# Retention and two gated MLP layers on one core: another order of loads, slots and banks at the start and in a span's first quad

## What was changed

The decay table is loaded in three parts: the first two blocks of q's decay, then the small columns and the causal mask behind unit 1's q and k, then the other two blocks. The first weights are loaded ahead of unit 6's q, and the second weights right behind unit 7. ScalarE scales one k tile per unit instead of three ahead. One more matmul of zeros stands between the scores of units 0 and 1. GpSimd scales the q of unit u ahead of the k of unit u - 1 in spans 1 and 2. The operand of p3 is summed and split by VectorE in spans 1 and 2, by GpSimd in span 0 alone. In a span's first quad p4 takes bank 2, once u2 has read it, and the third sum and h22 go to slots A21 and H21. Layer 2's first weights are rounded on ScalarE ahead of the tail's later items, and the sums and splits of x in layer 2 move two items later.

```diff
@@ -42,7 +42,7 @@
-S1, U2, U3, H22, A22, A11, H21, A21, H12, A12 = range(10)
+S1, U2, U3, A22, A11, H21, A21, H12, A12 = 0, 1, 2, 4, 5, 6, 7, 8, 9
 X11, X12, X21, X22, SUM2 = 0, 2, 4, 6, 8
@@ -77,13 +77,11 @@
-SUMS_LATE = {3: [("s3", 0), ("s3", 1)], 4: [("s2", 0), ("s1", 0)], 5: [("s4", 0)], 6: [("s2", 1), ("s1", 1)], 7: [("s4", 1)]}
-HIGHS_LATE = {0: [("p1", 0), ("p1", 1)], 1: [("p2", 0), ("p2", 1)], 4: [("p7", 0), ("p7", 1)], 5: [("p4", 0), ("p6", 0)],
-              6: [("p5", 0), ("p3", 0)], 7: [("p4", 1), ("p6", 1)], 8: [("p5", 1), ("p3", 1)]}
-LOWS_LATE = {1: [("p1", 0), ("p1", 1)], 2: [("p2", 0), ("p2", 1)], 4: [("p7", 0)], 5: [("p7", 1), ("p4", 0)], 6: [("p6", 0)],
-             7: [("p5", 0), ("p3", 0)], 8: [("p6", 1)], 9: [("p5", 1), ("p4", 1), ("p3", 1)]}
-
-MADE_LATE = [2, 3, 9, 10]
+SUMS_LATE = {5: [("s3", 0), ("s3", 1)], 6: [("s2", 0), ("s1", 0)], 7: [("s4", 0)], 8: [("s2", 1), ("s1", 1)], 9: [("s4", 1)]}
+HIGHS_LATE = {2: [("p1", 0), ("p1", 1)], 3: [("p2", 0), ("p2", 1)], 6: [("p7", 0), ("p7", 1)], 7: [("p4", 0), ("p6", 0)],
+              8: [("p5", 0), ("p3", 0)], 9: [("p4", 1), ("p6", 1)], 10: [("p5", 1), ("p3", 1)]}
+LOWS_LATE = {3: [("p1", 0), ("p1", 1)], 4: [("p2", 0), ("p2", 1)], 6: [("p7", 0)], 7: [("p7", 1), ("p4", 0)], 8: [("p6", 0)],
+             9: [("p5", 0), ("p3", 0)], 10: [("p6", 1), ("p5", 1)], 11: [("p4", 1), ("p3", 1)]}
 FIRST_ROOM = 7
@@ -156,13 +154,13 @@
         def quad_banks(s, q):
-            order = ((0, 3, 2, 1), (0, 3, 1, 2), (0, 2, 3, 1), (0, 1, 2, 3))[q if q < 1 else (q - 1) % 3 + 1]
+            order = ((0, 2, 3, 1), (0, 1, 2, 3), (0, 3, 1, 2))[q % 3]
             return [up_banks(s)[i] for i in order]
...
             if q == 0:
-                return (bank_1[:, :], work[:, H22, :], bank_4[:, :], bank_3[:, :])[k]
+                return (bank_1[:, :], work[:, H21, :], bank_2[:, :], bank_3[:, :])[k]
             if q == QUADS - 1:
@@ -211,7 +209,8 @@
-        table_first, table_in, zeroed, halves = sem("table_first"), sem("table_in"), sem("zeroed"), sem("halves")
+        table_first, table_in, table_rest = sem("table_first"), sem("table_in"), sem("table_rest")
+        zeroed, halves = sem("zeroed"), sem("halves")
         q_in_first, k_in_first = [sem(f"q_in_first{i}") for i in range(8)], [sem(f"k_in_first{i}") for i in range(8)]
@@ -326,27 +325,31 @@
-            sp.dma_start(tb[:, 0:P], table[:, 0:P]).then_inc(table_first, 16)
+            small = slice(KT * P, TABLE_WIDTH)
+            sp.dma_start(tb[:, 0:2 * P], table[:, 0:2 * P]).then_inc(table_first, 16)
             load_q(0)
             load_k(0)
-            sp.dma_start(tb[:, P:TABLE_WIDTH], table[:, P:TABLE_WIDTH]).then_inc(table_in, 16)
             load_q(1)
             load_k(1)
+            sp.dma_start(tb[:, small], table[:, small]).then_inc(table_in, 16)
             load_v(0)
             load_kn(0)
+            sp.dma_start(tb[:, 2 * P:KT * P], table[:, 2 * P:KT * P]).then_inc(table_rest, 16)
             for u in range(2, AHEAD):
...
                 load_kn(u - 1)
-            load_weights(0)
+                if u == 5:
+                    load_weights(0)
             load_v(AHEAD - 1)
             load_kn(AHEAD - 1)
+            load_weights(1)
             load_wd(0, 0)
...
                     n = QUADS * s + q + 1
-                    if n < QUADS * SPANS and not (q == 0 and s >= PAIRS):
+                    if n < QUADS * SPANS and not (q == 0 and (s == 0 or s >= PAIRS)):
                         load_weights(n)
@@ -486,17 +489,17 @@
                         pe.wait_ge(xlo_done, NS * s + LOW_PLACE[name, 1] + 1)
-                    if name in ("p7", "p4"):
+                    if name == "p7":
                         to = bank_4
                     if name == "p6" and s < PAIRS:
+                        y_taken(AHEAD * (s + 1) - 1 - (s == 0))
+                    if name == "p5" and s < PAIRS:
                         state_taken(AHEAD * (s + 1) - 1 - (s == 0))
-                    if name == "p5" and s < PAIRS:
-                        y_taken(AHEAD * (s + 1) - 1 - (s == 0))
                 elif name == "p1":
...
                     if q == 1:
-                        pe.wait_ge(u2_done, n)
+                        pe.wait_ge(u3_done, n)
                     else:
@@ -506,7 +509,10 @@
                 if name == "p4":
-                    pe.wait_ge(u3_done, n + 1)
+                    if q == 0:
+                        pe.wait_ge(u2_done, n + 1)
+                    else:
+                        pe.wait_ge(u3_done, n + 1)
                 if name == "p3":
@@ -516,7 +522,7 @@
                             pe.wait_ge(t_in[n % 2][kt], 16 * (place_loaded(n) + 1))
-                    opens = kt == 0 and (name in ("p1", "p6", "p5") or (q == 0 and name == "p7"))
+                    opens = kt == 0 and (name in ("p1", "p6", "p5") or (q == 0 and name in ("p7", "p4")))
                     nc.tensor.matmul(to[:, :], w[:, kt, 0, i, :], x_hi[:, i, kt, :], start=opens, stop=False,
@@ -558,11 +564,15 @@
-            pe.wait_ge(zeroed, 1)
-            for _ in range(WARM_UP):
-                nc.tensor.matmul(banks[7][:, :], state[:, 0, 0, :], state[:, 0, :, :].rearrange("p b t -> p (b t)"),
-                                 start=True, stop=True)
+            def warm_up(count):
+                for _ in range(count):
+                    nc.tensor.matmul(banks[7][:, :], state[:, 1, 0, :], state[:, 1, :, :].rearrange("p b t -> p (b t)"),
+                                     start=True, stop=True)
+
+            pe.wait_ge(zeroed, 2)
+            warm_up(WARM_UP)
             scores(0)
+            warm_up(1)
             scores(1)
@@ -666,6 +676,12 @@
+            def x3_sum(s, kt):
+                dve.wait_ge(x_copied, COPIES * s + 2 + kt + 1)
+                dve.wait_ge(summed, NSUM * s + SUM_PLACE["s2", kt] + 1)
+                nc.vector.tensor_tensor(work[:, X12 + kt, :], work[:, X12 + kt, :], work[:, SUM2 + kt, :],
+                                        ALU.subtract).then_inc(x3_summed, 1)
+
             def x2_sum(s, which, kt):
@@ -714,6 +730,8 @@
                     split_low(s, "p4", kt)
+                    if s:
+                        x3_sum(s, kt)
                     split_low(s, "p6", kt)
@@ -721,15 +739,21 @@
                     x_sum(s, "s1", kt)
-                    if s == 0:
-                        update_state(AHEAD - 2)
+                    if s:
+                        x3_sum(s, kt)
                     split_low(s, "p6", kt)
...
                     split_low(s, "p5", kt)
+                    if s == 0:
+                        update_state(AHEAD - 2)
                     split_low(s, "p4", kt)
+                    if s:
+                        split_low(s, "p3", 0)
                     for item in lows:
                         gate_low(s - 1, *item)
+                    if s:
+                        split_low(s, "p3", 1)
@@ -782,17 +806,23 @@
                     dve.wait_ge(u2_done, n + 1)
-                    dve.wait_ge(x3lo_done, 2 * s + 1)
-                bank, other = (quad_banks(s, q)[3], U2) if q == 0 else (quad_banks(s, q)[1], S1)
-                nc.vector.tensor_tensor(work[:, U3, :], bank[:, :], work[:, other, :], ALU.add).then_inc(u3_done, 1)
+                    if s:
+                        dve.wait_ge(rows1_out[3], 16 * s)
+                        dve.wait_ge(xlo_done, NS * s + LOW_PLACE["p4", 1] + 1)
+                    nc.vector.tensor_tensor(work[:, A21, :], quad_banks(s, q)[3][:, :], work[:, U2, :],
+                                            ALU.add).then_inc(u3_done, 1)
+                else:
+                    nc.vector.tensor_tensor(work[:, U3, :], quad_banks(s, q)[1][:, :], work[:, S1, :],
+                                            ALU.add).then_inc(u3_done, 1)
...
                 dve.wait_ge(u3_done, n + 1)
-                if q == 0:
-                    dve.wait_ge(x3lo_done, 2 * (s + 1))
-                nc.vector.tensor_tensor(hidden(s, q, 1), quad_banks(s, q)[2][:, :], work[:, U3, :],
+                if q == 0 and s:
+                    dve.wait_ge(rows1_out[2], 16 * s)
+                    dve.wait_ge(xlo_done, NS * s + LOW_PLACE["p4", 0] + 1)
+                nc.vector.tensor_tensor(hidden(s, q, 1), quad_banks(s, q)[2][:, :], work[:, U3 if q else A21, :],
                                         ALU.add).then_inc(h22_done, 1)
@@ -800,8 +830,8 @@
                     dve.wait_ge(rows1_out[2], 16 * s)
-                bank, other = (quad_banks(s, q)[3], U2) if q == 0 else (quad_banks(s, q)[1], S1)
-                nc.vector.tensor_tensor(hidden(s, q, 2), bank[:, :], work[:, other, :], ALU.add).then_inc(h21_done, 1)
+                nc.vector.tensor_tensor(hidden(s, q, 2), quad_banks(s, q)[1][:, :], work[:, S1 if q else A21, :],
+                                        ALU.add).then_inc(h21_done, 1)
@@ -835,17 +865,20 @@
                     gate(s, q, 0)
+                    gate_low(s, 1, q)
```

(88 more changed lines are left out.)

## The computation

```python
for t in range(S):                       # B, H, S, D = 4, 8, 768, 64
    state = gamma * state + outer(k[t], v[t])
    y[t] = scale * q[t] @ state
x = y as (B * S, 512)
h = x @ w_in                             # 3072 x 512 by 512 x 2048
x = (h * cos(h)) @ w_out                 # 2048 x 512
h = x @ w2_in
g = where(h >= 1, h, where(h <= -1, 0, (h + 1) ** 2 / 4))
out = g @ w2_out
```

## Where the time went without the edit

| what | value |
|---|---|
| time, median of 3 runs | 1102.44 us (1101.61 to 1102.63) |
| profiled execution, its own time | 1101.37 us |
| span of the profiled execution | 1099.6 us |
| granted TensorE clock, mean | 0.995 |
| PE busy | 1077.3 us, 98% |
| DVE busy | 681.1 us, 62% |
| ACT busy | 517.9 us, 47% |
| POOL busy | 242.2 us, 22% |
| PE share of the chain of waits | 86% |
| PE's waits on other engines: for q_sb by POOL, for g_lo by DVE | 4.2 us in 9, 4.4 us in 7 |

### Its profile

How to read it: one execution, slowest core, us unless ns; L and a number is a source line. 1 busy time by engine, 2 the same in 40 slices (tenths; PEclk the granted TensorE clock), 3 DMA queues, 4 the chain that set the end, 5 groups by cost and what they waited for, 6 DMA issues and landing times.

```text
span 1099.6 us, 14473 instructions
## 1 busy us (share of the span) xinstructions
PE 1077.3 (98%) x5572; PEld 888.7 (81%) x5572; DVE 681.1 (62%) x1021; ACT 517.9 (47%) x846; POOL 242.2 (22%) x278
## 2 busy tenths in 40 slices
PE   7899999999999999999998999999999999999998
PEld 5788888778888888888886888888888888888887
DVE  4777674566666545666658666656666646666632
ACT  5687763236656423666654454443323343323332
POOL 3977722330000122000116577500000000000000
PEclk8999999999999999999999999999999999999999
DMA  9355554424223442323252544550333350423111
GB/s 339 127 208 210 193 195 148 144 77 162 99 113 134 153 135 86 135 107 133 87 182 87 211 172 172 180 212 11 121 119 134 134 182 1 148 99 128 67 39 39
DMA packets 44452, 149.12 MB, mean 136 GB/s; under 512 B 4704, under 2 KB 4832, under 8 KB 42336
## 3 DMA queue, kind: packets, MB, share of 16 engines
q1 hardware_dynamic: 44384, 148.20, 37.8%
HBM read 106.24 MB, written 41.94 MB: 135 GB/s over the span
## 4 chain that ended last, share of the span: by engine, by line
PE 86%; DVE 4%; DMA 3%; POOL 3%; ACT 2%; SPq 1%; issue 1%; DVEq 0%; ACTq 0%; POOLq 0%
PE bank L520 13%; PE bank L524 13%; PE bank L522 13%; PE bank L554 8%; PE bank L555 8%; PE bank L553 8%; PE bank L549 7%; PE bank L550 6%; PE bank L551 6%; DMA kn_sb<-in_k_n 2%; PE bank L429 2%; POOL q_sb L1140 1%; DVE g_lo L769 1%; POOL kn_sb L1148 1%; DVE x_lo L702 1%; PE bank L456 1%
## 5 line engine op out<-in xcount | busy, mean ns | idle before, releaser
L520 PE MATMUL bank<-x_hi,tw 128*128 128x512 f32 x672 | 262.4, 390 | 3.8 <-DVE work L795 2.3
L524 PE MATMUL bank<-x_hi,tw 128*128 128x512 f32 x672 | 262.2, 390 | 0.0
L522 PE MATMUL bank<-x_lo,tw 128*128 128x512 f32 x672 | 262.0, 390 | 0.0
L549 PE MATMUL bank<-g_hi,wd_hi 128*128 128x512 f32 x384 | 152.7, 398 | 4.4 <-DVE g_lo L769 4.4
L520 PEld LDWEIGHTS bank<-x_hi,tw 128*128 128x128 f32 x672 | 126.6, 188 | 31.5 <-issue 4.9
L550 PE MATMUL bank<-g_lo,wd_hi 128*128 128x512 f32 x384 | 149.7, 390 | 0.0
L551 PE MATMUL bank<-g_hi,wd_lo 128*128 128x512 f32 x384 | 149.6, 390 | 0.0
L553 PE MATMUL bank<-wd_hi,g_hi 128*128 128x512 f32 x384 | 149.4, 389 | 0.0
L554 PE MATMUL bank<-wd_lo,g_hi 128*128 128x512 f32 x384 | 149.4, 389 | 0.0
L555 PE MATMUL bank<-wd_hi,g_lo 128*128 128x512 f32 x384 | 149.4, 389 | 0.0
L524 PEld LDWEIGHTS bank<-x_hi,tw 128*128 128x128 f32 x672 | 126.5, 188 | 26.4
(11 more groups left out here) (94 smaller groups left out, 1409.9 us busy)
## 6 DMA issues: line engine op xcount, KB each, us to landing
tw<-t_scratch SPq DMA_DIRECT2D x64, 896.0 KB, 6.4
t_scratch<-tw SPq DMA_DIRECT2D x16, 1792.0 KB, 7.5
work<-x_scratch SPq DMA_DIRECT2D x24, 256.0 KB, 3.6
raw<-in_w1u SPq DMA_DIRECT2D x16, 256.0 KB, 3.3
wd_raw<-in_w1d SPq DMA_DIRECT2D x8, 512.0 KB, 8.8
q_sb<-in_q_t SPq DMA_DIRECT2D x16, 256.0 KB, 2.7
k_sb<-in_k_t SPq DMA_DIRECT2D x16, 256.0 KB, 3.4
v_sb<-in_v_n SPq DMA_DIRECT2D x16, 256.0 KB, 3.1
```

Of the source, the lines that this page charges most:

```text
L520: nc.tensor.matmul(to[:, :], w[:, kt, 0, i, :], x_hi[:, i, kt, :], start=opens, stop=False, skip_group_check=True)
L522: nc.tensor.matmul(to[:, :], w[:, kt, 0, i, :], x_lo[:, i, kt, :], start=False, stop=False, skip_group_check=True)
L524: last = nc.tensor.matmul(to[:, :], w[:, kt, 1, i, :], x_hi[:, i, kt, :], start=False, stop=kt == 1, skip_group_check=True)
L549: nc.tensor.matmul(to[i][:, :], wd_hi[:, f, cols], g_hi[:, slot, :], start=opens, stop=False)
```

## Forecast, written ahead of the run

TensorE, busy for 98% of the span, was taken as the bound. Start, first quad, units, VectorE's list and layer 2 summed to 1 + 3 + 3.5 - 1 + 0.5 = 7 us: 1095.4 us, range 1090.5 to 1100.5.

## On the chip

The kernel now needs 1.1% less time.

The changed kernel takes 1090.26 us (median of 4 runs, 1089.99 to 1090.84) beside 1102.03 us for the kernel before in the same comparison: ratio 0.9894, 95% interval 0.9877 to 0.9911. It is 11.8 us faster; the profiled spans are 1088.2 and 1099.6 us, 11.4 us apart.

A forecast was written before the change was run, and what follows sets the result against it.

The forecast's parts named there:

- Start: Start of the kernel: two early waits go, one of about 2.5 us for unit 6's q comes; 1 us gained.
- way to slower: Spans 1 and 2, unit 6's q: 4 us lost at each, while the first quad keeps its waits; 1106 us.
- First quad: Waits for two sums: the first goes, the second shrinks to about 1.3 us, half the clock's dip goes; 3 us gained.
- Units: Inside spans 1 and 2: nearly all of the nine waits for q, 4.2 us together, goes; 3.5 us gained.
- VectorE's longer list: Spans 1 and 2: VectorE takes over p3's operand, about 2.7 us of work in each busy stretch; 1 us lost.
- Layer 2: Layer 2's later sums and earlier weights: perhaps 0.5 us gained.

## Afterwards

### Why the prediction had the direction and most of the places right, and the size wrong

It forecast 7 us, 1095.4 us; the change gained 11.8 us, to 1090.26 us, just beyond the fast end of the range. TensorE runs the same matmuls in both kernels, so the starts of the same matmul in both traces give the lead of the changed kernel. Of the 11.4 us between the profiled spans 4.9 come from GpSimd's order between the units of spans 1 and 2 (q ahead of the k before it), 3.0 from the start and the first quad, 2.7 from layer 2's sums, splits and first weights at the end of span 2, and 0.8 from p3's operand on VectorE. The main cause of the outcome is the first: with GpSimd's order alone turned in the kernel before, the kernel took 1096.45 us where the kernel before took 1102.64, and TensorE gained the same 4.9 us between the units. Of the 4.4 us that the forecast fell short, 2.2 are layer 2's, 1.8 VectorE's list and 1.4 the units, less 1.0 that the start and the first quad gave too little. The step that failed in VectorE's list, and by the traces in layer 2 as well, is this: the prediction took VectorE's busy time for work, and put at nothing what GpSimd's neighbouring operations add to it (an operation of 0.69 us takes up to 1.78 us beside one).

- **Start, forecast 1 us gained with a new wait of 2.5 us for unit 6's q.** TensorE waited 2.48 us for it, and led by 0.6 us at the first product. The wait held. The sum left out the stretch at the half clock behind it, which the prediction had only in its way to slower: the sixteen score matmuls took 1.92 us instead of 1.16, and the whole stretch cost 1.5 us of the lead. That the total still came near 1 us is partly luck, as the early waits gave 4.7 us.
- **First quad, forecast 3 us.** 2.45 us were gained. The parts differ: a wait of 1.3 us for ScalarE's copy of p1 came where 1.5 us for the third sum went, the second wait shrank from 2.3 to 1.1 us as forecast (1.3), and the stretch at the half clock went entirely, not by half. At the first down product 3.3 us were gained; two short pauses behind it, at 60 and 67 us, took 0.8 back. This term is the least certain: with GpSimd's order alone turned, the untouched first quad waited 2.2 instead of 3.8 us for its sums and had no stretch at the half clock, so part of what the change seems to gain here is a slow first quad in the profile before. At the matmul that the kernel before starts at 111 us, the changed kernel and five variants of it lead by 2.4 to 3.0 us, and that kernel with an untouched start by 0.8. So 1.6 to 3.0 us belong to the start and the first quad together, where 4 were forecast.
- **Units, forecast 3.5 us.** 4.9 us: the term was undersized. The nine waits for q count 4.2 us in TensorE's list of waits, and the forecast took most of that; TensorE's starts show that all of it went and 0.7 us more. A listed wait of 0.40 us between two units was a step of 0.45 us in the lead, and listed waits of 0.73 and 0.76 us, where VectorE and GpSimd also overlapped (q scaled in 1.74 instead of 1.24 us), were steps of 0.84 us. The mechanism is as said: the load of k starts only when the outer product before has ended and takes 2.6 us; its scaling stood ahead of the next q. With the old order put back in the changed kernel, the nine waits returned with 4.6 us and the kernel took 1096.94 us instead of 1090.26.
- **VectorE's longer list, forecast 1 us lost.** This step was wrong in sign: 0.8 us were gained in the tail of span 0, and nothing changed in that of span 1. It counted VectorE's busy time as work. Part of it was waiting inside instructions: operations that take 0.69 us alone took 1.67 to 1.78 beside GpSimd's making of p3's operand. With four more operations but without that neighbour VectorE was done sooner. With p3's operand back on GpSimd, everything else as changed, two VectorE operations took 1.77 and 1.67 us again and the traces show the 0.8 us lost in that tail; the times, 1091.45 and 1090.26 us, have intervals that overlap, so the size rests on the traces.
- **Layer 2, forecast 0.5 us.** 2.7 us were gained: the term was undersized, and by the traces for the same omission. In the kernel before, GpSimd's sums and low parts of the first weights ran beside VectorE's sums of x (1.6 us each instead of 0.65), low parts of g came late, and TensorE waited up to 1.5 us. In the change GpSimd is through with the weights before VectorE begins the sums. With this part put back the kernel took 1093.58 us. And with the order as changed but twelve more GpSimd additions at that place, which nobody waits for, it took 1101.93 us. That shows directly that the neighbour's work lengthens VectorE's operations and makes TensorE wait, and that the new order alone does not hold the gain. How the 2.7 us divide between the neighbour that went and VectorE's sums that stand later in the list was not separated.

The Trainium skill, page "SBUF — State Buffer", section "Who interferes with whom", says that "A DVE instruction with two SBUF inputs contends with a GpSimd instruction that reads SBUF". By the section "Terms" of the same page, the pair of ports that both use is held for the full instruction, and the loser waits instead of sharing the rate. The traces agree: 0.69 us becomes 1.75 us, the twelve additions follow each other every 1.69 us, and both engines take turns. The wait stands in the trace as a longer instruction, not as idle time.

The prediction's strongest way to slower combined VectorE's added work, which was to hold back two down products in each of two spans (4 us), unit 6's late q with a stretch at the half clock (4 us), and the first quad's waits left as they were. The first is the same wrong step. The second came as priced, 4.1 us, but took only what the removed early waits had given. The third did not come.

How the gain of the start and the first quad divides between the split table, the loads, ScalarE's order and the banks is argued from the traces; only the one additional matmul of zeros between the scores of units 0 and 1 was taken out by itself, and the kernel took 1091.00 us without it, not told apart from 1090.26.

### What to carry to other kernels

In a list that an engine runs in order, put what is ready early and needed early ahead of what waits for a late load: turning two short operations round on an engine busy for 22% of the span gave 4.9 us on the engine busy for 98%. Before work is moved from GpSimd to VectorE or back, look at the duration of VectorE's operations with two SBUF inputs in that stretch beside their duration elsewhere: here 1.67 to 1.78 us instead of 0.69 meant that they stood behind GpSimd, and taking the work over was cheaper than having it done beside them. To value waits, match the starts of the same instructions in both traces. The list of waits misled in both directions: 4.2 us of waits were worth 4.9 between the units, while at the start the removed waits and slow stretches gave 4.7 us, of which a new wait and the clock behind it took back 4.1. And take a second trace of unchanged code before a gain of a microsecond is credited to an edit.

### What was not expected of the hardware

- VectorE (0.69 us) and GpSimd (1.16 to 1.3 us alone for 128x512) alternated instruction by instruction at 1.67 to 1.71 us a pair over 20 us; neither went ahead by two.
- A VectorE operation that took one input from PSUM kept 0.68 us right between two that took 1.77 and 1.67 us, but GpSimd was idle in most of its time, so this run does not show whether it would have been slowed.
- Nearly the same wait for unit 6's q was followed by the half clock in some runs and not in another: in the profiles of the changed kernel and four variants the wait was 2.48 to 3.38 us long and a stretch of 3.4 us at the half clock followed; with GpSimd's order put back the wait was 2.8 us long, the mean granted clock of the run was 1.0, and the first product started at 37.08 instead of 38.35 us. The next wait, for ScalarE's copy of p1, then grew from 1.3 to 2.6 us and took that back. A difference of a microsecond in the start between two runs is therefore no sign of what was changed. The lost time of one such stretch is seen in the first quad of the kernel before: product matmuls start every 0.43 us for 3 us instead of every 0.23, 1.6 us in all.
